# Attention levels run in pairs on TensorE, the odd level of a pair on copies of K and R

**Profiler page.** One profiled execution on the slowest core, in us unless ns is written; L12 is line 12 of the kernel. 1 busy time (PEld: TensorE's weight loads), 2 busy tenths in 40 slices (PEclk: granted clock), 3 DMA queues, 4 the chain that ended last, 5 costly groups with the idle time before them and its releaser, 6 DMA issues.

```text
span 1084.6 us, 20729 instructions
## 1 busy us (share of the span) xinstructions
PE 1054.7 (97%) x8455; PEld 914.7 (84%) x8455; DVE 613.5 (57%) x918; ACT 481.1 (44%) x902; POOL 242.7 (22%) x255
## 2 busy tenths in 40 slices
PE   7889899999999999999999999999999999999998
PEld 6788788787878887888788888899999999989998
DVE  6777986868486748665866333534334343333433
ACT  2647335433433343344334333745445454544543
POOL 8242753534153514451432000000000000000000
PEclk8999999999999999999999999999999999999999
DMA  7653440422143123403200412201001010010000
GB/s 133 123 138 82 81 71 19 67 40 32 43 56 52 21 55 45 65 6 67 34 5 2 134 59 74 88 1 59 2 1 59 1 59 1 1 59 1 30 1 29
DMA packets 146462, 51.38 MB, mean 47 GB/s; under 512 B 116256, under 2 KB 144064, under 8 KB 146368
## 3 DMA queue, kind: packets, MB, share of 16 engines
q1 hardware_dynamic: 146368, 50.06, 22.5%
HBM read 39.52 MB, written 9.44 MB: 45 GB/s over the span
## 4 chain that ended last, share of the span: by engine, by line
PE 86%; DVE 6%; issue 2%; ACT 1%; DMA 1%; SPq 0%; POOL 0%; DVEq 0%; POOLq 0%; ACTq 0%
PE ps L814 25%; PE ps L849 18%; PE ps L841 18%; PE ps L824 12%; PE ps L728 4%; PE ps L686 3%; PE ps L773 2%; PE ps L780 2%; PE ps L734 1%; DVE work L1236 1%; DVE RKW L1092 1%; DVE A L1165 1%; PE ps L788 1%; DVE hl L1224 1%; DVE A L1120 1%
## 5 line engine op out<-in xcount | busy, mean ns | idle before, releaser
L814 PE MATMUL ps<-xh,WS 128*128 128x512 f32 (+1 forms) x1008 | 251.9, 368 | 6.9 <-DVE WS L1246 5.6
L870 ACT ACTIVATE hh<-work 128x512 fp32r<-128x512 f32 (+1 forms) x180 | 108.5, 603 | 229.7 <-DVE work L1236 147.5
L814 PEld LDWEIGHTS ps<-xh,WS 128*128 128x128 f32 x1008 | 170.5, 188 | 35.7 <-DVE WS L1246 7.9
L849 PE MATMUL ps<-WS,hh 128*128 128x384 f32 x768 | 195.5, 335 | 0.6 <-DVE hl L1220 0.6
L841 PE MATMUL ps<-xh,WS 128*128 128x512 f32 x576 | 161.3, 392 | 0.0
L1263 DVE SCALAR_TENSOR_TENSOR work<-work,ps 128x512 f32<-128x512 f32 x96 | 66.0, 688 | 164.9 <-ACT work L1033 164.9
L824 PE MATMUL ps<-hh,WS 128*128 128x512 f32 (+1 forms) x504 | 158.0, 369 | 0.8 <-DVE hl L1224 0.8
L598 POOL TENSOR_TENSOR RKW<-RKW,WL 128x256 f32<-128x256 f32 x144 | 122.3, 868 | 140.6 <-PE ps L728 95.2
L849 PEld LDWEIGHTS ps<-WS,hh 128*128 128x128 f32 x768 | 139.8, 188 | 8.1 <-DVE hl L1220 1.1
L814 PE MATMUL ps<-xl,WS 128*128 128x512 f32 (+1 forms) x504 | 131.7, 370 | 0.0
L849 PE MATMUL ps<-WS,hl 128*128 128x384 f32 x384 | 128.8, 335 | 0.0
(11 more groups left out here) (93 smaller groups left out, 1291.5 us busy)
## 6 DMA issues: line engine op xcount, KB each, us to landing
nat<-in_w_dram SPq DMA_DIRECT2D x24, 192.0 KB, 3.7
nat<-in_r_dram SPq DMA_DIRECT2D x24, 192.0 KB, 4.6
nat<-in_k_dram SPq DMA_DIRECT2D x24, 192.0 KB, 5.2
V<-in_v_dram SPq DMA_DIRECT2D x24, 192.0 KB, 4.7
x_scratch<-work SPq DMA_DIRECT2D x12, 384.0 KB, 3.2
nat<-x_scratch SPq DMA_DIRECT2D x6, 768.0 KB, 6.2
out_dram<-A SPq DMA_DIRECT2D x5, 768.0 KB, 4.3
RKW<-in_moe_w_in_dram SPq DMA_DIRECT2D x16, 192.0 KB, 2.5
```

Source lines behind the costliest of these rows:

```text
L814: last = mm(val(m, j) if second else ps[:, GATE, t], gate_w(a, second, j, c), xp[b][:, c, t], start=(i == 0 and c == 0), stop=(i == 2 and ...
L849: last = mm(ps[:, ACC2 + b, 0:HD], hp[ap][:, j % 2, b * P:(b + 1) * P], down2_w(wp, j), start=(j == 0 and i == 0), stop=(j == F2 - 1 and i ...
L870: return nc.scalar.activation(o, i, ACT.Copy)
```

**Old kernel.**

| what | value |
|---|---|
| median of 3 runs | 1085.62 us (1084.71 to 1086.37) |
| the profiled execution | 1086.29 us, span 1084.6 us, mean granted clock 0.995 |
| TensorE matmuls busy | 1054.7 us, 97% of the span |
| VectorE busy | 613.5 us, 57% |
| ScalarE busy | 481.1 us, 44% |
| GpSimd busy | 242.7 us, 22% |
| ScalarE copy or cast, 128x512 f32 (page, line 870) | 603 ns mean of one |
| line 728, the matmuls of levels 1 to 5, all 12 q | x1600, 107.6 us to 577.1 us for all of 128x64 form |
| idle of TensorE before line 728 | 14.5 us put down to VectorE's line 1092 (28 times), 8.9 us with no releaser seen (25 times) |

**Computes.**

```python
for t in range(S):
    cur = np.einsum('bhd,bhe->bhde', u[None] * kt, vt)
    y[:, :, t] = np.einsum('bhd,bhde->bhe', rt, state + cur)
    state = wt[:, :, :, None] * state + np.einsum('bhd,bhe->bhde', kt, vt)
# x = y as tokens (3072) x channels (384)
x = ((1 / (1 + np.exp(-(x @ w_gate)))) * (x @ w_val)) @ w_out
h = x @ w2_in
out = np.where(h > 0, h, np.exp(np.minimum(h, 0)) - 1) @ w2_out
```

**Patch.** From q = 2 on (block 1 and later) the order of the stages is C1 D1 L1 L2 C3 D3 L3 L4 C5 D5 L5 L6 in place of L1 ... L6. C copies on ScalarE what the odd level will read: the second halves of R to RB and the first halves of K to KB, for both batches in three copies. D is the scaling of R (VectorE) and K (GpSimd) in place for the even level, which had followed the odd level's matmuls and now waits for the copies alone. L then runs the odd level from the copies and the even level from R and K right behind it, with no dense matmuls between them. The masked copies of both levels follow the even level. RB takes the place where the first layer's output x2 was put together (this output now goes into xs), and KB is W's place. The weights of EVEN are new, and EVEN takes SHORT's place in the one half-width set (q 2 and 3).

```diff
+    def paired(q):
+        return q >= HALF
+    PAIRED = STAGES[:3] + sum(([f"C{i}", f"D{i}", f"L{i}", f"L{i + 1}"] for i in range(1, NL, 2)), []) + STAGES[-3:]
...
+    EVEN.update({(f"{x}{i}", b): n for i in range(1, NL, 2) for x, ns in (("C", (0.5, 0.7)), ("D", (0.5, 2.2))) for b, n in enumerate(ns)})
+    EVEN.update({(f"L{i}", b): 0 for i in range(1, NL, 2) for b in range(U)})
...
-                steps = spread(THIRDS[m], beside, room, EVEN if len(SETS[m][1]) == 2 else SHORT)
+                steps = spread(THIRDS[m], beside, room, EVEN)
...
-        x2 = work[:, 0:KC * TOK].rearrange("p (c t) -> p c t", c=KC)
+        RB = work[:, 0:G * P].rearrange("p (e g t) -> p e g t", g=G, e=2)
+        KB = W
...
 # GpSimd
+                elif name[0] == "D":
+                    li = int(name[1:])
+                    pool.wait_ge(a_copied, copied(q, li))
+                    pool.wait_ge(p_k, level(q, li - 1, b))
+                    next_level_k(q, li, b)
...
 # TensorE
+                    if paired(q) and li % 2:
+                        pe.wait_ge(a_copied, copied(q, li))
...
+                                if li % 2:
+                                    last = mm(bank[own, g * C:(g + 1) * C].rearrange("p (e t) -> p e t", e=2),
+                                              KB[:, g, own], RB[:, :, g, c * C // 2:(c + 1) * C // 2], start=True, stop=True)
+                                    continue
...
 # ScalarE
+                elif name[0] == "C" and b == 1:
+                    li = int(name[1:])
+                    L = 2 ** li
+                    act.wait_ge(d_r, scaled(q, li - 1, b))
+                    for e in range(2):
+                        rows = slice(e * HP, (e + 1) * HP)
+                        copy(RB[rows, e].rearrange("q g (i l) -> q g i l", l=L), blocks(R[rows, e], L)[:, :, :, 1, :])
+                    act.wait_ge(p_k, level(q, li - 1, b))
+                    last = copy(blocks(KB, L)[:, :, :, 0, :], blocks(K, L)[:, :, :, 0, :])
+                    last.then_inc(a_copied, 1)
...
+                        if set_of(q) > HALF or hf == 0:
+                            act.wait_ge(x2_stored[hf], 16 * max(q // HALF - 1, 1))
...
+                    if m + 1 < NS:
+                        act.wait_ge(d_xlo, KC * (m + 2))
                     for c in range(KC):
-                        copy(x2[:, c, t], acc(m, c)).then_inc(a_x2, 1)
+                        copy(xs[:, c, t], acc(m, c)).then_inc(a_x2, 1)
...
 # VectorE
+                elif name[0] == "D":
+                    li = int(name[1:])
+                    dve.wait_ge(a_copied, copied(q, li))
+                    dve.wait_ge(d_w, NL * q + li)
+                    dve.wait_ge(d_r, scaled(q, li - 1, b))
+                    next_level_r(q, li, b)
...
+                    if paired(q):
+                        if b == 1:
+                            for x in (li - 1, li):
+                                if x < NM:
+                                    masked_copies(q, x)
```

More of the change, by code:

```diff
@@ L70, in build @@
     FIRST = STAGES[:-2] + ["Z", "S", "X"]
-    PARTS = [[("a", q, name, b) for name in (STAGES if q else FIRST) for b in range(1 if name == "X" else U)]
-             for q in range(NQ)]
+    def paired(q):
+        return q >= HALF
+    PAIRED = STAGES[:3] + sum(([f"C{i}", f"D{i}", f"L{i}", f"L{i + 1}"] for i in range(1, NL, 2)), []) + STAGES[-3:]
+    PARTS = [[("a", q, name, b) for name in (PAIRED if paired(q) else STAGES if q else FIRST)
+              for b in range(1 if name == "X" else U)] for q in range(NQ)]
     USES = sum(PARTS, [])
-    PLACE_OF = {use: x for x, use in enumerate(USES)}
+    TENSOR = [use for use in USES if use[2][0] not in "CD"]
+    PLACE_OF = {use: x for x, use in enumerate(TENSOR)}
     GATE, VAL, ACC, ATTN = 0, 1, 2, 5
@@ L89, in shares @@
         return name in ("S", "Z") or name[0] == "L" and not quarters(q)
-    FILLS = [use for use in USES if not (shares(use[1], use[2]) and use[3] > 0)]
+    FILLS = [use for use in TENSOR if not (shares(use[1], use[2]) and use[3] > 0)]
     BANKS, FILL_BEFORE, latest = {}, {}, {}
@@ L279, in build @@
         p_const, p_masks, p_zero = sem("p_const"), sem("p_masks"), sem("p_zero")
+        a_copied = sem("a_copied")
         p_shift, p_diag, p_k, p_sw = (sem(n) for n in ("p_shift", "p_diag", "p_k", "p_sw"))
@@ L359, in scaled, with copied @@
             return level(q, li, b) - 2 * (q - carried(q))
+        def copied(q, li):
+            return NL // 2 * (q - HALF) + li // 2 + 1
         def state_ready(eng, q):
@@ L477, in store_x2 @@
                     t = slice(hf * TH, (hf + 1) * TH)
-                    sp.dma_start(x2_dram[:, :, n * TOK + t.start:n * TOK + t.stop].rearrange("c p t -> p c t"), x2[:, :, t]
+                    sp.dma_start(x2_dram[:, :, n * TOK + t.start:n * TOK + t.stop].rearrange("c p t -> p c t"), xs[:, :, t]
                                  ).then_inc(x2_stored[hf], 16)
@@ L524, in _ @@
             sp.wait_ge(p_sw, 2 * carried(NQ))
-            sp.wait_ge(s_att, len(USES))
+            sp.wait_ge(s_att, len(TENSOR))
             load_x2(0)
@@ L605, in attention @@
                     next_level_k(q, 0, b)
-                elif name[0] == "L":
+                elif name[0] == "D":
[3 more added lines that the diff above has]
+                    next_level_k(q, li, b)
+                elif name[0] == "L" and not (paired(q) and int(name[1:]) % 2):
                     li = int(name[1:])
@@ L617, in attention @@
                         pool.wait_ge(p_zero, 6)
+                        pool.wait_ge(d_wlo, N1)
+                        for e in range(2):
+                            gp.memset(RB[(1 - e) * HP:(2 - e) * HP, e], 0.0).then_inc(p_zero, 1)
+                            pool.wait_ge(p_zero, 7 + e)
                     if q >= HALF:
@@ L670, in attention @@
                 hf = q % HALF
+                if name[0] in "CD":
+                    return
                 bank = ps[:, bank_of("a", q, name, b), :]
@@ L690, in attention @@
                     L = 2 ** li
-                    if not quarters(q):
+                    if paired(q) and li % 2:
+                        pe.wait_ge(a_copied, copied(q, li))
+                    elif not quarters(q):
                         pe.wait_ge(d_r, scaled(q, li - 1, b))
@@ L889, in attention @@
                         copy((None, K, W, KM)[x][:, g, :], src).then_inc(a_evac, 1)
+                elif name[0] == "C" and b == 1:
+                    li = int(name[1:])
+                    L = 2 ** li
+                    if q == HALF and li == 1:
+                        act.wait_ge(p_zero, 8)
+                    act.wait_ge(d_r, scaled(q, li - 1, b))
+                    for e in range(2):
+                        rows = slice(e * HP, (e + 1) * HP)
[3 more added lines that the diff above has]
+                    last.then_inc(a_copied, 1)
                 elif name[0] == "L" and int(name[1:]) >= NM:
@@ L1123, in near_entries, with masked_copies @@
                     near[own, 2 * x * PR:2 * (x + 1) * PR].unsqueeze(2).to_broadcast([n, 2 * PR, n // 2, 2]))
+            def masked_copies(q, li):
+                L = 2 ** li
+                C = COLS[li]
+                if li > 1:
+                    dve.wait_ge(d_mask, masked(q, li - 1))
+                for c in range(TILES[li]):
+                    own, half = slice(c * C, (c + 1) * C), slice(c * C // 2, (c + 1) * C // 2)
+                    mask = masks[own, li, half].bitcast(I32).rearrange("p (i l) -> p i l", l=L).unsqueeze(1)
+                    if quarters(q):
+                        for e in range(2):
+                            head = ps[:, bank_of("a", q, f"L{li}", e), :]
+                            last = nc.vector.copy_predicated(
+                                blocks(A[own, :, e, own], L)[:, :, :, 1, :], mask.to_broadcast([C, G, C // (2 * L), L]),
+                                head[own, 0:G * C // 2].rearrange("p (g i l) -> p g i l", g=G, l=L))
+                    else:
+                        bank = ps[:, bank_of("a", q, f"L{li}", 1), :]
+                        last = nc.vector.copy_predicated(
+                            blocks(A[own, :, :, own].rearrange("p g e t -> p (g e) t"), L)[:, :, :, 1, :],
+                            mask.to_broadcast([C, 2 * G, C // (2 * L), L]),
+                            bank[own, 0:G * C].rearrange("p (x i l) -> p x i l", x=2 * G, l=L))
+                    last.then_inc(d_mask, 1)
             def attention(q, name, b):
                 hf = q % HALF
-                bank = ps[:, bank_of("a", q, name, b), :]
                 pairs = slice(b * PR, (b + 1) * PR)
@@ L1138, in attention @@
                     next_level_r(q, 0, b)
-                elif name[0] == "L":
+                elif name[0] == "D":
                     li = int(name[1:])
-                    L = 2 ** li
+                    dve.wait_ge(a_copied, copied(q, li))
+                    dve.wait_ge(d_w, NL * q + li)
```

(13 more changed lines are left out.)

**Effect.** Run time went up by 3.5%.

The changed kernel took 1123.77 us (median of 4 runs, 1123.46 to 1129.26) where the kernel before took 1085.76 us: 1.0353 times as long (95% interval 1.0330 to 1.0376). The forecast was 1081 us, within 1074 to 1088.

The account below looks back on a forecast made before the run. TensorE was taken to bound the kernel where the change acts, except in the half-width set (VectorE busy 69.0 of 83 us). 1085.6 - 8.4 + 4 + 1 = 1082, lowered to 1081 us for level 1's operand; 8 in 10 within 1074 to 1088.

Parts of the forecast that it names:

- Each visit that goes saves 0.28 us, 8.4 us in all: TensorE leaving the dense layer for a level and returning loses 0.09 + 0.07 + 0.12 us; 30 fewer visits save 8.4 us.
- A small further saving: Level 1's contiguous operand may save a little, taking the forecast from 1082 to 1081 us.
- The copies are off the path as such, the engine is busy 44%: ScalarE's 90 added copies, about 0.6 us each, 54 us in all, are off the path but lengthen the chain between pairs.
- VectorE's masked copies hold up a gate product by some 6 us, level 4 may be 0.5 to 1 us late, 4 us in all: Behind levels 1 and 2, both masked copies follow the scaling on VectorE; dense work waits, level 4 late once per q.
- 1 us more in the half-width set: In the half-width set the spacing shrinks and VectorE is near its limit, adding 1 us.
- The forecast's worst case: TensorE waits 0.4 us for scaling and copies at each of 30 pairs, plus 3 us half-width: about 1089 us; slower 0.23.

**Why the prediction was wrong.**

The main cause of the 38 us by which the kernel became slower is the place of ScalarE's three copies in that engine's fixed order. They stood behind a cast that waits for VectorE's gate product, which in turn stood behind the masked copies of two levels. With the copies moved to the end of the stage before each pair (so ahead of that cast and of other casts and sigmoids, and ahead of the score copies of level 4), and nothing else moved, the kernel took 1087.23 us in place of 1123.77. Before the change it took 1085.76.

- **"Each visit that goes saves 0.28 us, 8.4 us in all": right, and a little low.** A visit is TensorE's way from the dense layer to a level and back; a full set is the dense work of one block of steps, with two q of attention beside it, and the half-width set has half as much dense work. Where nothing waits, a full set with six visits fewer is 1.96 us shorter, 0.33 us a visit; with 48 visits added to the kernel before, each cost 0.36 us. That is 7.8 us in the four full sets; the six visits of the half-width set were not measured by themselves, and thirty times 0.33, 9.9 us, is an estimate. In the changed kernel the saving is buried under the loss. A small further saving that the prediction gave to level 1's operand, now contiguous, does not show: 32 matmuls took 1.15 us before and from the copies.

- **"The copies are off the path as such, the engine is busy 44%": this step failed.** It looked at how full ScalarE is and at how long the copies are (1.8 us), and not at what stands ahead of them. Between the first and the second pair of a full set's second q, ScalarE was idle for 8.57 us and then ran the cast and the copies at once; level 3 began 2.79 us late. A full set is 8.05 us longer in the changed kernel than in the one with the copies first: 5.1 are idle time of TensorE (5.33 against 0.20 us) and the rest is busy time, 1.7 of it the lower clock, 1.2 not taken apart. Four sets make 32 us.

- **"VectorE's masked copies hold up a gate product by some 6 us, level 4 may be 0.5 to 1 us late, 4 us in all": the first half was right, the size was not.** The product did wait behind 2.23 us of scaling and 4.14 us of masked copies. The prediction stopped there. It did not follow the product to the cast, the cast to the copies, and the copies to TensorE. With the masked copies alone moved behind the product, the wait at level 3 vanished and the kernel took 1112.3 us, 11.5 less. So this link matters, but undoing it leaves other waits of TensorE for the copies, 9.9 us in all, while moving the copies ahead leaves none.

- **"1 us more in the half-width set": 12.6 us were measured** (78.8 to 91.4 us). In that set dense work is half as wide, and TensorE was already idle for 7.4 us of it. With the copies first it still took 88.2 us. With q 2 and 3 unpaired (their odd levels still read RB and KB, into which nothing was copied) it took 81.7 us at the new spacing and 78.8 us at the old one. Giving the pairs the old room without unpairing them gave 91.1 us, so with pairs the narrow spacing was not what held the set up. Which part of 6.5 us is the longer chain of scaling, copying and scaling, and which the extra load on ScalarE's order, was not separated.

- **The clock was left out of the sum.** The mean granted clock went from 0.995 to 0.983, which is at most 13.6 us of the 36.7 by which the span grew. Half of that lies in the full sets, 1.7 us in each: there the clock fell to 0.50, the 1.2 GHz level, behind the 2.79 us wait. The other half lies in the half-width set (0.91, 0.83 and 0.95 over stretches of 20, 20 and 31.7 us), which ran at 0.83 from 120 to 140 us with waits of 1.5 and 2.4 us at 114.8 and 123.8 us; what it cost there, beside TensorE's other idle time, was not measured. Moving the masked copies took the long wait away, and with it the fall in the full sets. The Trainium skill, page "TensorE: Matmul & The Clock Gate", section "What's actually happening", says that the gate passes half or all of the pulses by how busy the engine has been; the windows here agree, 0.50 and 1.00 with mixtures only where a window holds a change.

- **The forecast's worst case** (a wait of 0.4 us at each of 30 pairs and 3 us in the half-width set, given as 1089 us) had the right sign and the wrong shape: not a little everywhere but 2.8 us once in two q, at the one pair where a cast of the dense layer falls in the wrong spot. Its terms, with the 8.4 us saved, come to 1092 us and not to 1089; the range of the forecast ended below both.

On order within an engine, the Trainium skill, page "TensorE: Matmul & The Clock Gate", in the table at its head, gives ScalarE and VectorE strict first-in, first-out queues. The trace agrees: copies whose inputs were ready at about 486 us began at 491.31, behind the cast.

**What to carry to other kernels.**

When a step is handed to an engine that is half idle, its busy share says little. Write down what stands ahead of it in that engine's order and what each of those waits for, engine by engine, until the chain closes on TensorE; place a copy that feeds TensorE ahead of anything that waits for another engine. Gains of a third of a microsecond a visit are real, but one wait of 2.8 us in a set, with 1.7 us of lower clock behind it, costs more than the six visits saved there give back, and a set with half the dense work to hide in should be judged, and if need be left alone, by itself.

**What the runs showed beyond that.**

- Between dense matmuls and attention matmuls the weight loads pause for 0.36 us, whatever the visit's length (16 or 32 matmuls), and the whole visit costs 0.33 to 0.36 us. The Trainium skill, page "TensorEngine Tiling (Array Packing)", section "Key Properties", states that a change of tiling mode drains the engine. The traces agree, as each visit goes from tiles of 128*128 to 128*64, but no run here tells this from the change of operand type, fp32r to f32.

- Side by side without copies was dear: in the run that gave the half-width set more room, the levels of q 1, which have no copies, stood in pairs by mistake, and the first set alone grew by some 11 us. TensorE waited there 6.7 and 5.1 us until masked copies on VectorE were done and 3.8 us for a scaling, so the missing copies are not shown to be the only reason.

- VectorE's scaling of R (128x512, 100 times) took 837 ns on average before, 940 ns in the changed kernel and 805 ns with the copies first; it is the same instruction each time. In a full set VectorE was busy for 72.8 us before, 74.7 in the changed kernel and 69.3 with the copies first, so a part of what moving the copies gave back may have come by way of a faster VectorE. In the changed kernel VectorE and GpSimd are let go by the same copies and start together:

```profile
493.24 1.74 DVE L1146 TENSOR_TENSOR RKW<-RKW,WL 128x512 f32<-128x512 f32 x2 [2.49 <-ACT RKW L907]
493.28 2.20 POOL L618 TENSOR_TENSOR RKW<-RKW,WL 128x256 f32<-128x256 f32 x2 [7.87 <-ACT RKW L907]
```

 Two scalings take 1.29 us where GpSimd does not run beside them, as at 469.34 us in the kernel with the copies first. No run was made on this by itself, so the cause is argued, not shown.
